# An attention unit two steps later in a fused attention, MLP and experts kernel

## What was changed

- Unit 2 starts at step 1 and not at step -1, unit 3 at step 7 and not at 6. So the scores of unit 2, which TensorE made between the products of step 0 and step 1, come at the end of step 2. The copy of unit 2's queries into their spread form on ScalarE (`spread_queries(2)`) goes from ahead of the MLP into step 1.
- The weight block (0, 2) is split ahead of the MLP, before blocks (1, 0) and (1, 1), and not in step 0.
- For the later units VectorE normalises the attention weights behind the step's `squared_relu` and not before it.
- Chunks 2 and 3 of the MLP's weights are loaded as soon as the x of unit 0 is summed. Chunks 4 and 5 come ahead of unit 3's queries and keys and unit 2's values. The second batch's keys are loaded, as before, once unit 2 is scored.
- GpSimd pools the second batch's keys in step 5 (3 before) and its values in steps 9 and 11 (8 and 10 before).

```diff
--- before.py
+++ after.py
@@ -82,7 +82,7 @@
 POOLED_OUT1, OUT1 = 5, 2
 LATER_BANKS = (6, 7, 6, 6, 6)
 
-UNIT_AT = ((2, -1), (3, 6), (4, F_BLOCKS), (5, F_BLOCKS + 7))
+UNIT_AT = ((2, 1), (3, 7), (4, F_BLOCKS), (5, F_BLOCKS + 7))
 LAST_STAGE = 7
 
 T_FORMS_AT, T_HIGH_AT, B_HIGH_AT, PAIR_HIGH_AT, PROBS_AT = (31, 34), (32, 35), (38, 39), (44, 47), 40
@@ -95,6 +95,9 @@
 def later_units(n):
 
     return [(unit, n - first) for unit, first in UNIT_AT if 0 <= n - first <= LAST_STAGE]
+
+
+PRELUDE_SPLITS = ((0, 0), (0, 1), (0, 2), (1, 0), (1, 1))
 
 
 def split_table():
@@ -102,11 +105,10 @@
     table = {n: [] for n in range(MLP_STEPS)}
     for f in range(2, F_BLOCKS):
         j, fb = divmod(f, CHUNK_BLOCKS)
-        table[f - 2] += [(2 * j, fb), (2 * j + 1, fb)]
+        table[f - 2] += [b for b in ((2 * j, fb), (2 * j + 1, fb)) if b not in PRELUDE_SPLITS]
     return table
 
 
-PRELUDE_SPLITS = ((0, 0), (0, 1), (1, 0), (1, 1))
 SPLITS = split_table()
 
 
@@ -513,17 +515,18 @@
             load_half(0, 1)
             load_half(1, 1)
 
-            e.wait_ge(scored, 3)
+            e.wait_ge(x_summed, WINS)
             load_chunk(2)
             load_chunk(3)
 
+            e.wait_ge(scored, 3)
             e.wait_ge(pooled_k0, UNITS_PER_BATCH)
             e.dma_start(k_all[1][:, :, :, :], k_d[1].rearrange("u p h s -> p u h s")).then_inc(ld_k1, 16)
+            load_chunk(4)
+            load_chunk(5)
             load_queries(3)
             load_keys(3)
             load_values(2)
-            load_chunk(4)
-            load_chunk(5)
 
             e.wait_ge(v_summed, 2)
             e.wait_ge(scored, 2)
@@ -1049,9 +1052,8 @@
             copy_up(1)
             for b in range(MLP_TILES[0][1]):
                 x_high(b)
-            split_high((1, 0))
-            spread_queries(2)
-            split_high((1, 1))
+            for block in PRELUDE_SPLITS[2:]:
+                split_high(block)
 
             for n in range(MLP_STEPS):
                 tile, f = divmod(n, F_BLOCKS)
@@ -1073,7 +1075,7 @@
                 e.wait_ge(squared, n + 1)
                 e.activation(g_hi[n % 2][:, 0:width], h, ACT.Identity, bias=b_col).then_inc(g_hi_done, 1)
                 for unit, stage in later_units(n):
-                    if stage == 0 and unit > 2:
+                    if stage == 0:
                         spread_queries(unit)
                     elif stage == 2:
                         exps(unit)
@@ -1366,10 +1368,11 @@
                     if stage == 2:
                         maxima(unit)
                         pooled_maxima(unit)
-                    elif stage == 3:
+                squared_relu(n, XB * MLP_TILES[tile][1])
+                for unit, stage in later_units(n):
+                    if stage == 3:
                         normalise(unit)
                         pooled_normalise(unit)
-                squared_relu(n, XB * MLP_TILES[tile][1])
 
                 for t in range(TILES - 1):
                     if n == T_FORMS_AT[t]:
@@ -1517,16 +1520,16 @@
                 for unit, stage in later_units(n):
                     if stage == 0 and unit > 2:
                         pool_queries(unit)
-                if n == 3:
+                if n == 5:
 
                     e.wait_ge(ld_k1, 16)
                     e.wait_ge(pooled_scored, UNITS_PER_BATCH)
                     pool_keys()
-                elif n == 8:
+                elif n == 9:
                     e.wait_ge(ld_vraw1, 16)
                     e.wait_ge(pooled_out, UNITS_PER_BATCH)
                     pool_values(0)
-                elif n == 10:
+                elif n == 11:
                     e.wait_ge(ld_vraw1, 32)
                     pool_values(1)
 
```

## What the kernel has to compute

```python
def _attn_ref(q, k, v):                    # 2 batches, 8 heads, 576 tokens, 64
...
    q_d = q.reshape(B, H, Sd, factor, D).mean(axis=3)     # factor 4; k_d, v_d alike
    out_up = np.repeat(sm_attn(q_d, k_d, v_d), factor, axis=2)
    mask = np.abs(pos[:, None] - pos[None, :]) < factor
    scores = np.where(mask, scale * np.matmul(q, k.transpose(0, 1, 3, 2)), -1e9)
...
    return out_up + out_local

def _moe_ref(x, w_in, w_out, s, b):        # x 1152x512, w_in 512x2048
    r = np.maximum(x @ w_in, 0.0)
    return (s * (r * r) + b) @ w_out

def _moe2_ref(x, domain_probs, w1, w2):    # 4 experts, 1024 hidden
...
        h = np.maximum(x @ w1[e], 0.0)
        out += p[:, e:e + 1] * (h @ w2[e])
```

## Baseline

| what | value |
|---|---|
| median of the runs | 631.77 us |
| the profiled execution, and its span | 631.96 us, 629.8 us |
| TensorE (PE) busy | 616.7 us, 98% |
| VectorE (DVE), ScalarE (ACT), GpSimd (POOL) busy | 280.4, 236.1, 243.4 us |
| granted TensorE clock | 1.00 of full speed |

### Profiler output for the unedited kernel

The page is one execution under the profiler, slowest core; times in us unless marked ns, Lnnn a source line. Parts: engine busy times, 40 slices in busy tenths (PEclk is TensorE's granted clock), DMA queues, the critical chain, the costliest instruction groups (busy, mean ns, idle before and its releaser), DMA issues.

```text
span 629.8 us, 11280 instructions
## 1 busy us (share of the span) xinstructions
PE 616.7 (98%) x4750; PEld 573.4 (91%) x4750; DVE 280.4 (45%) x477; ACT 236.1 (37%) x443; POOL 243.4 (39%) x210
## 2 busy tenths in 40 slices
PE   4999999999999999999999999999999999999997
PEld 3699999999999999999888999888999888999886
DVE  7565663534345233656332356332455332455332
ACT  4866553334334424444320344320344420344220
POOL 5584460010004315785720286620286610384000
PEclk9999999999999999999999999999999999999999
DMA  8395310110000014110000410100320100300111
GB/s 349 107 416 191 111 35 0 53 36 2 1 1 1 1 33 168 34 40 29 33 1 0 168 64 5 35 0 17 152 68 1 34 1 21 147 34 2 51 50 50
DMA packets 9314, 40.02 MB, mean 64 GB/s; under 512 B 1184, under 2 KB 1312, under 8 KB 7712
## 3 DMA queue, kind: packets, MB, share of 16 engines
q1 hardware_dynamic: 9120, 39.19, 17.4%
q10 hardware_dynamic: 144, 0.12, 0.1%
HBM read 36.95 MB, written 2.36 MB: 62 GB/s over the span
## 4 chain that ended last, share of the span: by engine, by line
PE 96%; DVE 2%; ACT 1%; DMA 1%; issue 0%; SPq 0%; ACTq 0%
PE banks L797 31%; PE banks L720 28%; PE banks L687 15%; PE banks L707 15%; PE banks L594 1%; PE banks L607 1%; PE banks L645 1%; PE banks L657 1%; DMA q_in<-q_dram 1%; PE banks L623 1%; PE banks L616 1%; ACT banks L925 0%; PE banks L679 0%; PE banks L590 0%; DVE a_pool L1175 0%
## 5 line engine op out<-in xcount | busy, mean ns | idle before, releaser
L720 PE MATMUL banks<-t_form,a_form 128*128 128x288 f32 x768 | 117.7, 295 | 0.0
L797 PE MATMUL banks<-w_hi,eg_hi 128*128 128x512 f32 x288 | 112.1, 389 | 0.0
L797 PE MATMUL banks<-w_hi,eg_lo 128*128 128x512 f32 x288 | 112.1, 389 | 0.0
L797 PE MATMUL banks<-w_lo,eg_hi 128*128 128x512 f32 x288 | 112.0, 389 | 0.0
L720 PEld LDWEIGHTS banks<-t_form,a_form 128*128 128x128 f32 x768 | 107.3, 188 | 0.0
L687 PE MATMUL banks<-x,w_hi 128*128 128x384 f32 x376 | 98.1, 342 | 0.2 <-DVE g_lo L1303 0.2
L720 PE MATMUL banks<-b_form,a_form 128*128 128x288 f32 x576 | 92.0, 295 | 0.0
L1032 ACT ACTIVATE eg_hi<-h 128x1024 fp32r<-128x1024 f32 x36 | 38.2, 1060 | 118.8 <-PE banks L797 118.8
L720 PEld LDWEIGHTS banks<-b_form,a_form 128*128 128x128 f32 x576 | 81.8, 188 | 0.2
L687 PEld LDWEIGHTS banks<-x,w_hi 128*128 128x128 f32 x376 | 67.3, 188 | 1.6 <-issue 0.9
L1301 DVE SCALAR_TENSOR_TENSOR banks<-g_full,consts,banks 128x384 f32<-128x384 f32 x48 | 29.9, 622 | 80.2 <-ACT g_full L1070 80.1
(11 more groups left out here) (115 smaller groups left out, 837.7 us busy)
## 6 DMA issues: line engine op xcount, KB each, us to landing
a_raw<-w_dram SPq DMA_DIRECT2D x16, 512.0 KB, 3.2
w_lo_full<-w_dram SPq DMA_DIRECT2D x4, 2048.0 KB, 8.6
v_buf<-vwin_dram SPq DMA_DIRECT2D x6, 512.0 KB, 7.8
w_raw<-w_in_dram SPq DMA_DIRECT2D x3, 1024.0 KB
w_raw<-w_out_dram SPq DMA_DIRECT2D x3, 1024.0 KB
q_in<-q_dram SPq DMA_DIRECT2D x6, 384.0 KB, 5.6
out_dram<-acc SPq DMA_DIRECT2D x6, 256.0 KB, 2.0
v_tok<-vtok_dram SPq DMA_DIRECT2D x1, 1280.0 KB, 8.5
```

The lines of the kernel that those rows point to most:

```text
L720: mm = e.matmul(bank_of(u, which), w, m, start=start and k == 0 and j == 0, stop=k == KB // 2 - 1 and j == 2, skip_group_check=True)
L797: mm = e.matmul(bank, a[:, f, :], w[:, f, :], start=(f == 0 and j == 0), stop=(f == E_BLOCKS - 1 and j == 2))
```

## Measured

Run time went up by 0.67%.

The changed kernel is slower: 635.78 us median of 5 runs (635.51 to 635.96) against 631.49 us (630.96 to 632.02) for the kernel before beside it, a ratio of 1.0067 with a 95% interval of 1.0055 to 1.0078. The profiled executions have spans of 633.8 and 629.8 us, 4.0 us apart.

The account below looks back on a forecast made before the run. TensorE was taken to bound the kernel; at the MLP's start the 0.74 us gap goes and a 0.3 us wait comes, 0.4 us less, with nothing more from loads or normalisation: 631.4 us, range 630.3 to 632.6.

Parts of the forecast that it names:

- from 31.50 us on TensorE hardly ever waits: After the MLP's start: TensorE busy 26.00 of 26.00 us from 36 to 62 us, so side engines' speed is hidden.
- the reordered normalisation: Later units' attention weights on VectorE: expected to buy nothing, since no TensorE wait from 36 to 62 us hangs on it.
- The small gain at the MLP's start: Steps 0 to 2: work done by 33.72 us before is done by about 33.3 us, 0.4 us less.
- TensorE's gap of 0.74 us: Between the products of steps 0 and 1: idle part of the 2.90 us for unit 2's scores, expected to go.
- a wait of 0.3 us for block 0's squares: Ahead of step 2: product ends near 30.82 us, squares ready near 31.1 us, TensorE idles about 0.3 us.
- unit 2's scores: TensorE work moved from between steps 0 and 1 into step 2, not shortened: 2.16 us.
- Later keys of the second batch, and the chunks of weights behind them: Loaded some 6 us later, TensorE waits around steps 6 to 13: 633.5 us; slower by over 0.2%: chance 0.08.

## Afterwards

### Why the prediction was wrong

The main cause of the 4 us is one part of the change: VectorE normalises the attention weights of the four later units behind the step's squares, and TensorE then waits for the weights at each unit's turn, its transposition of them. The four waits are 1.21, 1.00, 0.58 and 0.57 us. With that part alone on the kernel before, the time is 635.85 us against 631.92; with that part alone undone in the changed kernel it is 632.32 us; with it kept and the turn put 2.1 us later it is 631.21 us. The prediction was 631.4 us, between 630.3 and 632.6; the time came out at 635.78 us.

- **The step that failed: from 31.50 us on TensorE hardly ever waits, so faster or slower side engines are hidden, and the reordered normalisation was put at nothing.** That TensorE was busy for 26.00 of 26.00 us (from 36 to 62 us) in the kernel before says that no wait showed there, not how near one was. Every hand-over to TensorE had a slack that busy time does not show. For unit 4 the weights were ready at 121.91 us and turned at 125.41: 3.50 us. The move put them 4.18 us later. The prediction never set these two numbers against each other; it called the reordered normalisation free because no wait hung on it before. It also read only the stretch of unit 2, while three of the four turns lie behind it.
- **How far the move reaches was not looked at.** "Behind the squares" sounds like the 2.45 us of the squares' chain. It is a whole step, since the ReLU that opens the chain waits for TensorE's second product of the same step, whose input has the same place in memory as the ReLU's output. The code and the page before told so ahead of the change: 81.9 of the 83.3 us that ScalarE idled ahead of these ReLUs were waits for that product. The move is 4.18 us, one step of the MLP.
- **The order of work on one engine is what turned this into a wait.** In the changed kernel VectorE ran nothing from 122.14 to 124.44 us. ScalarE's exponentials of unit 4 were done at 122.87 us, so the normalisation could have run from there; it stood in order behind the squares, which waited for the ReLU. The Trainium skill says in PSUM — Partial Sum Buffer, Engine vs sequencer instructions, that the queues of ScalarE, VectorE and GpSimd are strict FIFO. By that rule the trace agrees: the idle 2.30 us ahead of the squares at 124.44 us went by with the normalisation in line behind them.
- **The small gain at the MLP's start was right in mechanism, and its size came out by luck.** Forecast was 0.4 us: TensorE's gap of 0.74 us between the products of steps 0 and 1 gone, a wait of 0.3 us for block 0's squares in its place. Against its own start the MLP was 0.44 us ahead of the kernel before when step 3 began. But two terms were off by 0.24 us each, and cancel: the wait measured 0.54 us and not 0.3, and unit 2's scores took 1.92 us and not 2.16. In the changed kernel the four turns bury this gain; with the turns put later it comes out as 223.47 us against 223.92 from the MLP's start to the experts.
- **Later keys of the second batch, and the chunks of weights behind them, were named as the strongest way to a slower time, and they were not it.** No wait for a load or for pooled keys appears in the MLP in the changed kernel. The risk was looked for on the wrong engine.
- **The size of the loss.** The waits of 1.21, 1.00, 0.58 and 0.57 us add up to 3.36 us, and each stop costs about 0.2 us beyond what the profile lists (0.78 and 0.79 us for the last two), 0.8 us for four. A new wait ahead of unit 3's scores (0.17 us) and one for late squares that is gone (0.24 us at 78.31 us before) balance within 0.03 us, as the kernel with the turns put later shows. Step 3 came 0.18 us earlier: 0.44 us gained less a start of the MLP that is 0.26 us later, whose cause stays open. That is 3.36 + 0.8 - 0.18 = 3.98 us, beside 4.02 us between the two traces.

What the move was worth by itself also shows. With the normalisation ahead of the squares, and the units as late as in the changed kernel, the squares come late instead, and TensorE waits 0.55 us at unit 2 and 0.24 us at unit 3 (632.32 us). The second of these waits is there in the kernel before as well. Behind the squares both go; only the consumer has to be moved along, and then the time is 631.21 us.

### What to carry to other kernels

Where one engine is busy all the time, ask of each moved operation how long its result lay ready before it was read, and how much later the move makes it; compare the two before calling it hidden. The lateness is counted from what opens the work it is put behind, a buffer's release included, and not from that work's length: here one step of 4.2 us for a chain of 2.45. If a producer is moved back, move its reader back with it, as far as what the reader makes is not itself waited for.

### What the runs showed of the hardware

Very small operations on VectorE are not always small beside GpSimd. With only the normalisation moved, an addition of 12 columns took 0.88 us and one of 3 columns 0.57 us beside GpSimd's subtraction of weight blocks, and 0.17 and 0.16 us around unit 4, where GpSimd was idle. That is a part of why the waits of the first two units, in steps that also split weights, are longer than those of the last two. The changed kernel has it as well, at unit 2, VectorE and GpSimd:

```profile
49.59 1.28 POOL L1455 TENSOR_TENSOR w_lo<-w_raw,w_hi 128x512 fp32r<-128x512 f32 x1 [1.41 <-ACT w_hi L902]
49.71 0.23 DVE L1155 RECIPROCAL stat_loc<-stat_loc 128x12 f32<-128x12 f32 x1
...
50.32 0.57 DVE L1153 TENSOR_SCALAR sum_pool<-sum_pool 128x3 f32<-128x3 f32 x1
```

The addition that starts inside GpSimd's subtraction ends at 50.89 us, 0.02 us after the subtraction's 50.87. The reciprocal beside the same subtraction keeps the 0.23 us that it takes where GpSimd is idle. With the normalisation put back ahead of the squares, an addition of 12 columns takes 0.81 us and ends at 47.39 us, 0.03 us after a subtraction, and the next one, with GpSimd idle, takes 0.16 us. The Trainium skill's page SBUF — State Buffer, Summary: rules for kernel authors, says that the second of a VectorE and a GpSimd operation to issue fully blocks until the first finishes, if VectorE is in a 2-port mode or has two inputs from SBUF while GpSimd reads SBUF. The trace fits it in when these additions end and in that the addition of 12 columns at 49.50 us, which starts 0.09 us ahead of the subtraction, takes 0.17 us. No row shows VectorE's mode, so the rule is not shown to be the cause.

The other is the price of a stop in a stream of matmuls: about 0.2 us beyond the idle time that the profile lists, by the distance between the two traces at each of the last two turns. About 0.16 us of it is the part of the last matmul's row that the next one would have overlapped.
